# Probabilities turned by VectorE transposes into other quarters of the partitions, in an attention and two-layer feed-forward kernel

### Which function is being tuned?

```python
# q, k, v: (8 batches, 8 heads, 576, 64)
k_p = k.reshape(B, H, 72, 8, D).mean(axis=3)      # 72 pooled keys a head
v_p = v.reshape(B, H, 72, 8, D).mean(axis=3)
scores = matmul(q, k_p.T) / sqrt(D)
attn = softmax(scores)                            # 576 x 72 a head
x = concat_heads(attn @ v_p)                      # (4608, 512)
h = x @ w_in;  g = where(h > 0, h, exp(min(h, 0)) - 1);  x2 = g @ w_out
h = x2 @ w2_in;  g = P(h) / Q(h);  out = g @ w2_out
```

### Which lines change?

After the first unit, VectorE turns the probabilities: for each block of 96 tokens it makes 21 transposes, 12 of 32 partitions by 128 elements and 9 of 32 by 64, each written to a quarter of the partitions of `pt_raw`. The 15 TensorE transposes of a unit go. Each head's 72 pooled rows are laid out as 64 and 8, so that a pair of heads fills 128 partitions, and the 8 rows left over of four heads stand three times on 96 partitions, one matmul for their three products. The values' product takes 16 matmuls a unit in place of 24. The pooled values are laid out to match by other loads (11 pieces a batch in place of 10, 8 of them in the first half and 3 in the second). The three attention blocks start at steps 0, 3 and 6 in place of 0, 4 and 8. In the attention of the first unit TensorE still turns the probabilities, and now the queries too.

```diff
-NPIECE = 2 * NC
+SMAIN = 64
+SREM = SP - SMAIN
+NR = 2
+NPT = KT + NR
+NPIECE = NC + NPT
+KV_INC = [16] * (NC + KT) + [48] * NR
+KV_CUM = [sum(KV_INC[n] for n in range(j % 2, j + 1, 2)) for j in range(NPIECE)]
+KV_TOT = [sum(KV_INC[par::2]) for par in range(2)]
...
-KV_STEPS = [2, 3, 5, 6, 7, 9, 10, 11, 13, 14]
+KV_AT = [(0, 2), (0, 5), (0, 8), (0, 9), (0, 10), (0, 11), (0, 14), (0, 15), (1, 2), (1, 5), (1, 8)]
+SC_STEPS = [0, 3, 6]
...
-    pt_hi = nxt("pt_hi", [NC, UN], F32R)
-    pt_lo = nxt("pt_lo", [NC, UN], F32R)
-    vb_hi = nxt("vb_hi", [2, KT, 2, D], F32R)
-    vb_lo = nxt("vb_lo", [2, KT, 2, D], F32R)
-    v_hi = nxt("v_hi", [NC, D], F32R)
-    v_lo = nxt("v_lo", [NC, D], F32R)
+    pt_hi = nxt("pt_hi", [NPT, UN], F32R)
+    pt_lo = nxt("pt_lo", [NPT, UN], F32R)
+    vb_hi = nxt("vb_hi", [KT, 2, D], F32R)
+    vb_lo = nxt("vb_lo", [KT, 2, D], F32R)
+    vb_rem = nxt("vb_rem", [NR, 2, 2, D], F32R)
+    vr_hi = nxt("vr_hi", [NR, D], F32R)
+    vr = nxt("vr", [NR, D], F32)
...
+    pt_raw = nxt("pt_raw", [NPT, AT], F32)
...
+            def load_piece(bn, j, dst, landed):
+                one = slice(bn, bn + 1) if isinstance(bn, int) else bass.ds(bn, 1)
+                if j < NC:
+                    rows = P if j < NC - 1 else LASTROWS
+                    src = kv_rows[0][one, j * P:j * P + rows, :]
+                    sp.dma_start(dst[0:rows, :], src.rearrange("b r n -> (b r) n")).then_inc(landed, 16)
+                elif j < NC + KT:
+                    m = j - NC
+                    src = v_heads[one, 2 * m:2 * m + 2, 0:SMAIN, :]
+                    sp.dma_start(dst, src.rearrange("b h s n -> (b h) s n")).then_inc(landed, 16)
+                else:
+                    g = j - NC - KT
+                    src = v_heads[one, 4 * g:4 * g + 4, SMAIN:SP, :].rearrange("b h s n -> (b h) s n")
+                    for c in range(3):
+                        sp.dma_start(dst[c * TR:(c + 1) * TR, :], src).then_inc(landed, 16)
 
...
+            def q_transpose0(i):
+
+                pe.wait_ge(q0_in[i], 16)
+                if i == 0:
+                    pe.wait_ge(k2_done, 1)
+                a = att_set(-1, i)[0]
+                for c in range(KT):
+                    last = nc.tensor.transpose(a[:, c * AT:(c + 1) * AT], q_raw0[0:AT, i, c * P:(c + 1) * P],
+                                               ident[0:AT, 0:AT])
+                last.then_inc(qt_psum, 1)
+
...
-                    pe.wait_ge(pt_lo_done, b * 6 + r)
+                    pe.wait_ge(shifted, b * 6 + r)
...
-            def prob_transpose(b, half, i):
-                r = 3 * (half + 1) + i
-                pe.wait_ge(prob_done, b * 6 + (r + 1))
-                _, bk_b, z = att_set(b, i)
-                for c in range(NC):
-                    last = nc.tensor.transpose(bk_b[:, c * AT:(c + 1) * AT],
-                                               probs[z][0:AT, c * P:(c + 1) * P], ident[0:AT, 0:AT])
+            def prob_transpose0(i):
+                pe.wait_ge(prob_done, i + 1)
+                bk_a, bk_b, _ = att_set(-1, i)
+                for c in range(KT):
+                    nc.tensor.transpose(bk_b[:, c * AT:(c + 1) * AT],
+                                        prob_s[i][0:AT, c * P:(c + 1) * P], ident[0:AT, 0:AT])
+                for g in range(NR):
+                    cols = slice(H * SMAIN + g * AT, H * SMAIN + (g + 1) * AT)
+                    last = nc.tensor.transpose(bk_a[0:AT, g * AT:(g + 1) * AT], prob_s[i][0:AT, cols],
+                                               ident[0:AT, 0:AT])
                 last.then_inc(pt_psum, 1)
 
             def prob_v(b, half, m):
 
                 if m == 0:
                     pe.wait_ge(pt_lo_done, b * 6 + 3 * (half + 2))
-                    pe.wait_ge(vb_done, b * 4 + 4 * (half + 1))
+                    pe.wait_ge(vb_done, b * 2 + 2 * (half + 1))
                 if m >= 2 and not pro(b):
                     pe.wait_ge(xa_lo_done, b * 8 + (4 * (half + 1) + m - 1))
                 bank = pv_bank(b, m)
-                ops = [(vb, pt, m + j, j) for j in range(2)
-                       for vb, pt in ((vb_hi, pt_hi), (vb_lo, pt_hi), (vb_hi, pt_lo))]
-                for n, (vb, pt, c, j) in enumerate(ops):
-                    last = mm(bank[:, 0:UN], vb[:, j, m, :, :].rearrange("p a d -> p (a d)"),
-                              pt[:, c, :], start=(n == 0), stop=(n == len(ops) - 1))
-                last.then_inc(pv_psum, 1)
+                for n, (vb, pt) in enumerate(((vb_hi, pt_hi), (vb_lo, pt_hi), (vb_hi, pt_lo))):
+                    mm(bank[:, 0:UN], vb[:, m, :, :].rearrange("p a d -> p (a d)"), pt[:, m, :],
+                       start=(n == 0), stop=False)
+                mm(bank[:, 0:UN], vb_rem[0:AT, m // 2, m % 2, :, :].rearrange("p a d -> p (a d)"),
+                   pt_lo[0:AT, KT + m // 2, :], start=False, stop=True).then_inc(pv_psum, 1)
 
...
-                        if f in (3, 7, 11):
-                            prob_transpose(b, half, f // 4)
...
             def values_hi(b):
-                act.wait_ge(kv_summed, b * 10 + 20)
-                nc.scalar.mul(v_hi[:], v_sum[:], 1.0 / POOL).then_inc(v_hi_done, 1)
+                act.wait_ge(kv_summed, b * NPIECE + 2 * NPIECE)
+                for e in range(2):
+                    rows = slice(e * SMAIN, (e + 1) * SMAIN)
+                    nc.scalar.mul(vb_hi[rows, :, e, :], v_sum[rows, 0:KT, :], 1.0 / POOL)
+                nc.scalar.copy(vr_hi[0:AT], v_sum[0:AT, KT:NPT, :]).then_inc(v_hi_done, 1)
+
+            def q_out0(i):
+                act.wait_ge(qt_psum, i + 1)
+                nc.scalar.copy(q_ts[i][:].rearrange("p c t -> p (c t)"),
+                               att_set(-1, i)[0][:, 0:KT * AT]).then_inc(qt_done, 1)
 
...
             def prob_hi(b, half, i):
-                act.wait_ge(pt_psum, att_no(b, half, i) + 1)
-                nc.scalar.copy(pt_hi[:, :, i * AT:(i + 1) * AT],
-                               att_set(b, i)[1][:, 0:NC * AT].rearrange("p (c t) -> p c t", c=NC)
-                               ).then_inc(pt_hi_done, 1)
+                cols = slice(i * AT, (i + 1) * AT)
+                if pro(b):
+                    act.wait_ge(pt_psum, i + 1)
+                    bk_a, bk_b, _ = att_set(b, i)
+                    raw = bk_b[:, 0:KT * AT].rearrange("p (c t) -> p c t", c=KT)
+                    raw_r = bk_a[0:AT, 0:NR * AT].rearrange("p (c t) -> p c t", c=NR)
+                else:
+                    act.wait_ge(prob_t_done, steady_no(b, half, i) + 1)
+                    raw = pt_raw[:, 0:KT, :]
+                    raw_r = pt_raw[0:AT, KT:NPT, :]
+                nc.scalar.copy(pt_hi[:, 0:KT, cols], raw)
+                nc.scalar.copy(pt_hi[0:AT, KT:NPT, cols], raw_r).then_inc(pt_hi_done, 1)
 
...
             def values_lo(b):
                 dve.wait_ge(v_hi_done, b + 2)
-                nc.vector.scalar_tensor_tensor(out=v_lo[:], in0=v_sum[:], scalar=1.0 / POOL,
-                                               in1=v_hi[:].bitcast(F32), op0=ALU.mult,
-                                               op1=ALU.subtract).then_inc(v_lo_done, 1)
+                for e in range(2):
+                    rows = slice(e * SMAIN, (e + 1) * SMAIN)
+                    nc.vector.scalar_tensor_tensor(out=vb_lo[rows, :, e, :], in0=v_sum[rows, 0:KT, :],
+                                                   scalar=1.0 / POOL, in1=vb_hi[rows, :, e, :].bitcast(F32),
+                                                   op0=ALU.mult, op1=ALU.subtract)
+                nc.vector.scalar_tensor_tensor(out=vr[0:AT], in0=vr_hi[0:AT].bitcast(F32), scalar=v_neg[0:AT],
+                                               in1=v_sum[0:AT, KT:NPT, :], op0=ALU.mult, op1=ALU.add
+                                               ).then_inc(v_lo_done, 1)
 
             def q_transpose(b, half, i):
 
-                n = att_no(b, half, i)
-                z = att_set(b, i)[2]
-                if pro(b):
-                    dve.wait_ge(q0_in[i], QINC)
-                    src = q_raw0[:, i]
-                else:
-                    r = 3 * (half + 1) + i
-                    dve.wait_ge(q_in[r % 2], b * (3 * QINC) + QINC * ((r - 1) // 2))
-                    dve.wait_ge(scores_psum, n)
-                    src = q_raw[:, r % 2]
-                nc.vector.transpose(q_ts[z][:].rearrange("p c t -> p (c t)"),
-                                    src.rearrange("p m i d -> p (m i d)")).then_inc(qt_done, 1)
+                r = 3 * (half + 1) + i
+                dve.wait_ge(q_in[r % 2], b * (3 * QINC) + QINC * ((r - 1) // 2))
+                dve.wait_ge(scores_psum, att_no(b, half, i))
+                nc.vector.transpose(q_t[:].rearrange("p c t -> p (c t)"),
+                                    q_raw[:, r % 2].rearrange("p m i d -> p (m i d)")).then_inc(qt_done, 1)
+
+            def prob_transpose(b, half, i):
+
+                dve.wait_ge(prob_done, att_no(b, half, i) + 1)
```

(196 more changed lines are left out.)

### What did one profiled run look like?

The page is one execution under the profiler, slowest core; times in us unless marked ns, Lnnn a source line. Parts: engine busy times, 40 slices in busy tenths (PEclk is TensorE's granted clock), DMA queues, the critical chain, the costliest instruction groups (busy, mean ns, idle before and its releaser), DMA issues. The chain is left out here.

```text
span 1804.5 us, 30773 instructions
## 1 busy us (share of the span) xinstructions
PE 1774.1 (98%) x10738; PEld 1609.5 (89%) x10738; DVE 1186.0 (66%) x1999; ACT 926.0 (51%) x1730; POOL 547.3 (30%) x536
## 2 busy tenths in 40 slices
PE   6999999999999999999999999999999999999998
PEld 6999999999999999999999787888887888788887
DVE  6864655646546555465445887777777777777775
ACT  2533333333333333333336778676767676767675
POOL 2323332333333323333223232222222222222222
PEclk8999999999999999999999999999999999999999
DMA  9310211202111121021015101010101010101000
GB/s 231 82 37 21 65 28 46 52 11 77 26 40 46 28 62 38 22 66 27 19 44 167 50 1 47 1 47 1 47 1 48 1 47 1 48 1 47 1 24 24
DMA packets 134537, 75.45 MB, mean 42 GB/s; under 512 B 87280, under 2 KB 111856, under 8 KB 134384
## 3 DMA queue, kind: packets, MB, share of 16 engines
q1 hardware_dynamic: 130928, 73.06, 14.5%
q10 hardware_dynamic: 3456, 0.39, 0.2%
HBM read 54.53 MB, written 18.87 MB: 41 GB/s over the span
## 5 line engine op out<-in xcount | busy, mean ns | idle before, releaser
L1050 POOL TENSOR_TENSOR ga_lo<-g_a,ga_hi 128x288 fp32r<-128x288 f32 x256 | 209.1, 817 | 632.0 <-ACT ga_hi L619 632.0
L1056 POOL TENSOR_TENSOR gb_lo<-g_b,gb_hi 128x512 fp32r<-128x512 f32 x144 | 189.2, 1314 | 540.0 <-ACT gb_hi L662 540.0
L453 PE MATMUL hid<-xa_hi,w_hi 128*128 128x288 f32 x1024 | 307.4, 300 | 5.6 <-DVE w_lo L790 4.4
L453 PE MATMUL hid<-xa_hi,w_lo 128*128 128x288 f32 x1024 | 302.4, 295 | 0.0
L453 PE MATMUL hid<-xa_lo,w_hi 128*128 128x288 f32 x1024 | 301.9, 295 | 0.0
L466 PE MATMUL acc<-ga_hi,w_hi 128*128 128x288 f32 x1024 | 284.8, 300 | 0.0
L467 PE MATMUL acc<-ga_hi,w_lo 128*128 128x288 f32 x1024 | 279.8, 295 | 0.0
L613 ACT ACTIVATE e_a<-e_a 128x288 f32<-128x288 f32 x256 | 113.5, 443 | 303.4 <-DVE e_a L876 302.8
L876 DVE TENSOR_SCALAR e_a<-hid 128x288 f32<-128x288 f32 x256 | 116.3, 454 | 185.8 <-PE hid L453 184.0
L503 PE MATMUL acc<-w_hi,gb_hi 128*128 128x512 f32 x576 | 229.4, 398 | 3.3 <-ACT x_sb L627 2.5
L488 PE MATMUL hid<-xb_hi,w_hi 128*128 128x512 f32 x576 | 227.3, 395 | 2.2 <-issue 2.2
(11 more groups left out here) (91 smaller groups left out, 3373.5 us busy)
## 6 DMA issues: line engine op xcount, KB each, us to landing
x_t<-x_sb SPq DMA_DIRECT2D x64, 144.0 KB, 1.8
xb_lo<-x_t SPq DMA_DIRECT2D x9, 1024.0 KB, 5.6
out<-out_sb SPq DMA_DIRECT2D x36, 256.0 KB, 2.0
q_raw<-in_q SPq DMA_DIRECT2D x552, 16.0 KB, 1.7
kv_raw<-in_k SPq DMA_DIRECT2D x32, 256.0 KB, 2.6
kv_raw<-in_v SPq DMA_DIRECT2D x32, 256.0 KB, 2.6
w_raw<-in_moe_w_in SPq DMA_DIRECT2D x32, 256.0 KB, 3.6
w_raw<-in_moe_w_out SPq DMA_DIRECT2D x32, 256.0 KB, 4.3
```

The costliest lines, as they stand in the source:

```text
L453: last = mm(hid[f % 2][:, 0:UN], w[:, f, c * P:(c + 1) * P], x[half][:, c, :], start=(n == 0), stop=(n == 3 * KT - 1))
L1050: nc.gpsimd.tensor_tensor(ga_lo[:, f % 2, :], g_a[:, f % 2, :], ga_hi[:, f % 2, :].bitcast(F32), ALU.subtract).then_inc(ga_lo_done, 1)
L1056: nc.gpsimd.tensor_tensor(gb_lo[f // 2 % 2][:, f % 2, :], g_b[:, f % 2, :], gb_hi[f // 2 % 2][:, f % 2, :].bitcast(F32), ALU.subtract).the ...
```

### How long did it take before?

| | |
|---|---|
| median of 3 | 1807.51 us (1805.7 to 1809.28) |
| the profiled execution | 1806.21 us, span 1804.5 us |
| TensorE (PE) busy | 1774.1 us, 98% |
| VectorE (DVE) busy | 1186.0 us, 66% |
| ScalarE (ACT) busy | 926.0 us, 51% |
| GpSimd (POOL) busy | 547.3 us, 30% |

### What happened to the run time?

Slower: a run takes 12.9% more time than it did.

The kernel went from 1806.61 us to 2038.85 us (medians of four runs each): a ratio of 1.1285, 95% interval 1.1266 to 1.1305, or 232 us slower. The range of the prediction ended at 1905 us.

A forecast was written before the change was run, and what follows sets the result against it. TensorE bounds the first layer, but VectorE's lag stalls it about 6 us a unit against 3 saved: plus 3 us in 15 units, 45 us, cut to 37 us for blocks without a pooled piece. Predicted 1845 us, range 1785 to 1905 us.

The forecast's parts named there:

- sum of VectorE's work in a block: First layer, three steps: 4.2 + 3.4 + 0.57 + 0.66 + 4.0 + 1.03 makes 13.9 us of VectorE.
- the slack of 3.4 us a unit: First layer: the two hidden banks give about 3.4 us of slack against VectorE's lag.
- VectorE catching up behind the last block: Each first-layer unit: the steps after the last block let VectorE catch up; no separate size given.
- 9 to 10 us of shortfall a unit: First layer: VectorE falls behind TensorE 3.4 us a block, 9 to 10 us a unit.
- 3.0 us saved on TensorE: Each of 15 units: 15 transposes and 8 matmuls leave TensorE at 0.131 us, 3.0 us a unit.
- The transposes: VectorE's 21 per block: estimated 5.0 us, taken as 4.0 us for overlap of neighbours, 12 us a unit.
- The low part: VectorE's low part of the input, one term of a block's work: 0.66 us.
- TensorE's part of 10.5 us: TensorE's three steps per block, 72 matmuls and some 8 passes of scores, last about 10.5 us.
- the other terms: VectorE's block: steps 4.2 us, softmax 3.4 us, query transpose 0.57 us, pooled piece 1.03 us.
- The lower clock: Experiments' rival: pauses lower TensorE's clock, explaining 6 us a unit; filled pauses would give 1950 us or less; no chance given.
- Crowding alone: Experiments' rival: crowding of the attention blocks costs; spacing them differently would give 1920 us or less; no chance given.

### Why was the prediction wrong?

The direction and the mechanism were right: VectorE gets the turning, falls behind TensorE in the steps that carry the attention, and TensorE waits for `elu_join`, VectorE's second operation of each step. The size was wrong: 37 us forecast, 232 us measured. Two steps of the prediction failed: its sum of VectorE's work in a block, 13.9 us, was too low (the three blocks of a unit took 16.4, 15.9 and 14.6 us), and the slack of 3.4 us a unit, with VectorE catching up behind the last block, did not come. Forecast were 9 to 10 us of shortfall a unit, less the slack, less 3.0 us saved on TensorE: 3 us. Measured were 14.8 us a unit. The main cause of the outcome is the 21 VectorE transposes of a block: with 20 of them left out, and all else of the change kept, the kernel took 1824.45 us in place of 2038.85, so they carry 214 of the 232 us.

**The transposes were priced too low.** The prediction estimated 5.0 us a block from a longer transpose and a shorter operation (its own figures add up to 5.2), then took 4.0 us because neighbours might overlap. They do not: the longer ones started 0.31 us apart and lasted 0.30 us. The groups of VectorE by form after the change (300 to 1100 us; columns: count, busy us, mean ns of one, idle us before):

```profile
L893 DVE STREAM_TRANSPOSE pt_raw<-prob 32x128 f32<-32x128 f32 x396 | 119.4, 302 | 5.0
...
L896 DVE STREAM_TRANSPOSE pt_raw<-prob 32x64 f32<-32x64 f32 x297 | 69.6, 234 | 4.1
```

Halving the length saves 68 ns of 302, so 166 ns of each are fixed, more than half. From the first transpose to what followed them a block took 6.0 us, a unit 18 us and not 12. The Trainium skill, page "VectorE: DVE Perf Modes", section "The TRN2 errata — SBUF-src ops pay a fixed extra latency per instruction", says that VectorE's operations with SBUF sources run slower than specified by a fixed cost per instruction. The trace agrees in that a transpose has a fixed part, 166 ns here.

**The low part was priced too low.** The change splits it in two operations, and the prediction kept the 0.66 us of the old one. Measured: 1.65 us from the first to what followed (537.64 to 539.29 us). The second operation took 1.30 us in the median, and 0.40 us in the start-up, where one input lies in PSUM. In the slow case it ends 0.2 us after this operation of GpSimd, the scaling of the next block's probabilities (timeline of POOL after, start and length):

```profile
537.80 1.35 POOL L1142 TENSOR_TENSOR prob<-prob,row_inv 96x576 f32<-96x576 f32 x1 [0.34 <-DVE row_inv L928]
```

The Trainium skill, page "SBUF — State Buffer", section "Who interferes with whom", says that a VectorE instruction with two SBUF inputs and a GpSimd instruction that reads SBUF lock each other out, the later one waiting. The trace fits that: 538.07 to 539.37 us against 537.80 to 539.15 us. With the blocks at steps 0, 4 and 7, where that scaling falls elsewhere for a unit's first block, the same operation took 0.41 us in 16 of 45 cases, all of them with no GpSimd operation beside it; beside the scaling it took 1.30 us (15 cases), beside other GpSimd operations 0.95 us (14 cases). In the first unit of the changed kernel it was the other way once: this operation took 0.41 us and GpSimd's scaling beside it 2.82 us.

**Three steps of VectorE are 16.4 us, not 13.9.** TensorE's part of 10.5 us was about right (nine steps took 31.7 us before, with the 15 transposes), so VectorE falls 5.9 us behind in the first block of a unit and not 3.4. The second block's three steps took 15.9 us and the third's, with no further block behind it, 14.6 us (means of units 1 to 13). Of what the sum lacked in the first block, 2.0 us are the transposes and 1.0 us the low part; the other terms came out about 0.5 us lower. With 20 of the 21 transposes left out the three steps took 10.8 us, nearly level with TensorE.

**The slack was credited and did not come.** The prediction let the two hidden banks absorb 3.4 us a unit, and VectorE catch up in the steps behind the last block. From the `elu_join` of step 2 to that of step 11, the nine steps of the three blocks, a unit took 47.0 us, and 31.7 before; its other seven steps took 26.8 us, and 27.3 before. So the whole loss of 14.8 us a unit lies in the nine steps, and next to nothing of it comes back in the seven. The banks do shorten the first pause: TensorE waits for `elu_join` 1.43 us in step 5, then 4.86 and 4.25 us in steps 8 and 11. But VectorE does not have the rest of the unit to catch up, as the values' product in steps 12 and 13 needs its low part of the next unit's input (`x_lo`) and, every second unit, a new GpSimd operation on the values. With TensorE's pauses filled by idle matmuls it waited there 2.2 to 2.4 us for the first in six units, and 4.0 us for the second in seven others. In the changed kernel the second cost 1.6 to 2.5 us in seven units, and for the first TensorE came late enough, as its matmuls behind the third pause ran at half the clock.

**The saving on TensorE was mis-sized, and smaller.** It was set at 0.131 us for each of the 15 transposes and 8 matmuls, 3.0 us a unit. In the trace of the kernel before, five transposes of a block put off the second matmul behind them by only 0.45 us (it started at 420.30 us where the spacing of 0.131 us would have had it at 419.85), so 15 transposes were worth 1.35 us; with 1.05 us for the 8 matmuls, as forecast, that makes 2.4 us.

**The start was left out.** VectorE's first `elu_min` came at 44.02 us before and at 59.15 us after, 15 us later, and with 20 of the 21 transposes left out it still came at 58.79 us. The rest of the 32 us that were lost by the start of unit 1 fell in unit 0, and it went with the transposes. VectorE sums the first unit's value pieces ahead of its softmax, in order, and these now arrive late (timeline of VectorE after):

```profile
15.05 1.02 DVE L861 TENSOR_REDUCE v_sum<-kv_raw 128x64 f32<-128x512 f32 x1 [4.90 <-DMA kv_raw<-in_v]
...
31.18 1.01 DVE L861 TENSOR_REDUCE v_sum<-kv_raw 128x64 f32<-128x512 f32 x1 [4.77 <-DMA kv_raw<-in_v]
```

The pieces are now queued behind the queries of the first unit; that this order is what delays them was not tried.

**The lower clock did not make the loss.** TensorE's pauses of over 3 us were followed by stretches at 1.2 GHz, 212 us up to the end of the first layer against 20 before. Filling the pauses with idle matmuls cut these to 96 us, and the nine steps of the blocks still took 47.1 us a unit: where VectorE sets the pace, TensorE's slow running only takes the place of more waiting. The kernel even became 24 us slower (2063.35 us), as the waits at the values' product grew and TensorE ran at the lower clock behind them, where it set the pace itself: there 32 matmuls of one unit took 5.8 us at a granted clock of 0.72, in place of 4.2 us at 1.00.

**Crowding alone was not it.** With the blocks at steps 0, 4 and 7 in place of 0, 3 and 6 the kernel took 2030.62 us, 8 us less. TensorE's waits for the GpSimd operation at the values' product grew there from 14 to 22 us in all.

### What carries over to other kernels?

Moving work off a full engine pays only if the engine that takes it has room in the same steps: here 2.4 us of TensorE a unit were bought with 18 us of VectorE, whose result every second step of TensorE waits for. Price short instructions one by one, with the fixed part of the nearest row and no overlap between neighbours unless a row shows it, and sum the receiving engine's work over the crowded steps, not over the kernel: VectorE was 66% busy overall and still had no room there. Credit buffers with slack only where the engine behind catches up before its next result is needed: here that was the values' product right behind the last block, and not the end of the unit.

### What was not expected of the hardware?

A VectorE transpose of 32 partitions by 64 float32 took 234 ns and one of 32 by 128 took 302 ns, with starts 0.25 and 0.31 us apart, and the longer one lasted 292 to 307 ns over all pairs of quarters, whether it wrote to the quarter that it read or to another. Each of them wrote to another quarter than the one before it, so what a row of them into one quarter would take is not shown. Five TensorE transposes of 96 columns cost 0.45 us of TensorE's time, and the 21 on VectorE that did their work 6.0 us. One VectorE operation of 96 by 192 with two SBUF inputs took 0.41 us alone, 0.95 us beside a GpSimd operation of 0.8 us and 1.30 us beside one of 1.35 us. After TensorE's pauses of over 3 us its next matmuls ran at the lower level of the clock (granted 0.50, 19 records in 4 us in place of 31); the pauses of 1.4 us left it at 1.00, and pauses of 2.3 to 2.5 us came out both ways.
